# Second dense product in two 256-column halves per weight tile, and the last group's first dense product in pieces of 384 and 128 columns

### Which function is being tuned?

```python
def _moe2_ref(x, w_in, w_out, s, b):      # x 4608 x 512, w_in 512 x 2048, w_out 2048 x 512
    h = x @ w_in                          # first dense product
    r = np.maximum(h, 0.0)
    g = s * (r * r) + b
    return (g @ w_out).astype(np.float32) # second dense product
```

### What does the change do?

In `dense_down` a new helper, `split_mm_halves`, takes the place of `split_mm`: the three matmuls first for columns 0 to 255 of the bank, then for columns 256 to 511. In `dense_up`, for the last group and f > 0, each of the three matmuls is done for tokens 0 to 383 and then 384 to 511, the three of one piece in a row. The experts' products keep `split_mm`.

```diff
@@ -719,6 +719,18 @@
             pe.wait_ge(xa_done, UNITS)
 
 
+            def split_mm_halves(dst, lhs, col, rhs, first_, last_):
+
+                for d0 in (0, DM // 2):
+                    half = slice(d0, d0 + DM // 2)
+                    nc.tensor.matmul(dst[:, half], lhs[0][:, col:col + P], rhs[0][:, half], start=first_ and d0 == 0, stop=False,
+                                     skip_group_check=True)
+                    nc.tensor.matmul(dst[:, half], lhs[0][:, col:col + P], rhs[1][:, half], start=False, stop=False,
+                                     skip_group_check=True)
+                    last = nc.tensor.matmul(dst[:, half], lhs[1][:, col:col + P], rhs[0][:, half], start=False, stop=last_,
+                                            skip_group_check=True)
+                return last
+
             def split_mm(dst, lhs, col, rhs, first_, last_):
 
                 nc.tensor.matmul(dst, lhs[0][:, col:col + P], rhs[0], start=first_, stop=False)
@@ -803,11 +815,14 @@
 
                 pe.wait_ge(rel_done, FB * g + f)
                 hf, col = f // (FB // 2), (f % (FB // 2)) * P
+                cuts = ((0, 384), (384, GW)) if isinstance(g, int) and g == GROUPS - 1 and f > 0 else ((0, GW),)
                 for k_ in range(KD):
                     w = [wbuf[:, hl * PART + (hf * KD + k_) * CH + col:][:, 0:P] for hl in range(2)]
-                    nc.tensor.matmul(ps[:, HFB + f % 2, :], w[0], yT[0][:, k_, :], start=(k_ == 0), stop=False)
-                    nc.tensor.matmul(ps[:, HFB + f % 2, :], w[0], yT[1][:, k_, :], start=False, stop=False)
-                    last = nc.tensor.matmul(ps[:, HFB + f % 2, :], w[1], yT[0][:, k_, :], start=False, stop=(k_ == KD - 1))
+                    for t0, t1 in cuts:
+                        dst = ps[:, HFB + f % 2, t0:t1]
+                        nc.tensor.matmul(dst, w[0], yT[0][:, k_, t0:t1], start=(k_ == 0 and t0 == 0), stop=False, skip_group_check=True)
+                        nc.tensor.matmul(dst, w[0], yT[1][:, k_, t0:t1], start=False, stop=False, skip_group_check=True)
+                        last = nc.tensor.matmul(dst, w[1], yT[0][:, k_, t0:t1], start=False, stop=(k_ == KD - 1), skip_group_check=True)
                 last.then_inc(hf_full, 1)
 
             def dense_down(g, f):
@@ -819,7 +834,7 @@
                     pe.wait_ge(o_dve, 2 * g + 2)
                 rhs = [wbuf[:, WBUF + hl * PART + f * DM:WBUF + hl * PART + (f + 1) * DM] for hl in range(2)]
                 for i in range(GT):
-                    last = split_mm(ps[:, OB + i, :], gT[f % 2], i * P, rhs, f == 0, f == FB - 1)
+                    last = split_mm_halves(ps[:, OB + i, :], gT[f % 2], i * P, rhs, f == 0, f == FB - 1)
                     if f == FB - 1:
                         last.then_inc(o_full, 1)
 
```

### What did one profiled run look like?

The page is one execution under the profiler, slowest core; times in us unless marked ns, Lnnn a source line. Parts: engine busy times, 40 slices in busy tenths (PEclk is TensorE's granted clock), DMA queues, the critical chain, the costliest instruction groups (busy, mean ns, idle before and its releaser), DMA issues.

```text
span 1527.4 us, 24556 instructions
## 1 busy us (share of the span) xinstructions
PE 1452.4 (95%) x8604; PEld 1164.9 (76%) x8605; DVE 476.4 (31%) x855; ACT 474.8 (31%) x961; POOL 422.6 (28%) x279
## 2 busy tenths in 40 slices
PE   6887589999999999989999999999999999999996
PEld 4665468888888888877888888887888888888885
DVE  3786821111111111114332332323323332332321
ACT  5576223333333333322222222222222222222221
POOL 0155673844727826538110010101001010000101
PEclk9998699999999999999999999999999999999998
DMA  9699352423324324342010010101000010000000
GB/s 286 183 303 274 105 166 87 152 82 110 124 74 146 128 78 137 96 138 94 18 42 8 15 42 7 42 14 36 14 15 35 14 43 7 15 28 1 28 0 28
DMA packets 52591, 122.72 MB, mean 80 GB/s; under 512 B 6576, under 2 KB 12720, under 8 KB 52528
## 3 DMA queue, kind: packets, MB, share of 16 engines
q1 hardware_dynamic: 33872, 79.48, 17.3%
q10 hardware_dynamic: 12704, 23.41, 4.8%
q0 software_dynamic: 5952, 18.92, 3.5%
HBM read 90.52 MB, written 31.26 MB: 80 GB/s over the span
## 4 chain that ended last, share of the span: by engine, by line
PE 89%; DMA 4%; DVE 3%; issue 2%; ACT 1%; POOL 1%; ACTq 0%; SPq 0%; DVEq 0%
PE psum L724 18%; PE psum L726 18%; PE psum L725 18%; PE psum L810 9%; PE psum L808 9%; PE psum L809 9%; PE psum L772 2%; DMA q_sb<-in_q_dram 2%; PE psum L559 1%; PE psum L733 1%; PE psum L796 1%; DMA k_sb<-in_k_dram 1%; PE psum L661 1%; PE psum L620 1%; PE psum L674 1%
## 5 line engine op out<-in xcount | busy, mean ns | idle before, releaser
L1399 DVE SCALAR_TENSOR_TENSOR s_r_r<-r_relu,s_col 128x512 f32<-128x512 f32 x144 | 111.9, 777 | 457.4 <-ACT r_relu L1032 457.4
L534 POOL DMA_INDIRECT out_dram<-out_sb,out_row_of_y x36 | 35.9, 997 | 749.9 <-ACT out_sb L1042 741.7
L1032 ACT ACTIVATE r_relu<-psum 128x512 f32<-128x512 f32 x144 | 86.1, 598 | 484.5 <-PE psum L810 480.3
L808 PE MATMUL psum<-yT_hi,weights_split 128*128 128x512 f32 x576 | 228.2, 396 | 3.6 <-issue 2.3
L724 PE MATMUL psum<-weights_split,gT_hi 128*128 128x512 f32 x576 | 230.6, 400 | 0.7 <-POOL weights_split L451 0.4
L810 PE MATMUL psum<-yT_hi,weights_split 128*128 128x512 f32 x576 | 228.1, 396 | 0.4 <-issue 0.4
L809 PE MATMUL psum<-yT_lo,weights_split 128*128 128x512 f32 x576 | 227.7, 395 | 0.0
L726 PE MATMUL psum<-weights_split,gT_lo 128*128 128x512 f32 x576 | 227.6, 395 | 0.0
L725 PE MATMUL psum<-weights_split,gT_hi 128*128 128x512 f32 x576 | 227.6, 395 | 0.0
L449 POOL TENSOR_TENSOR weights_split<-weights_raw,one 128x1024 fp32r<-128x1024 f32 x72 | 139.1, 1932 | 218.0 <-PE psum L726 210.3
L451 POOL TENSOR_TENSOR weights_split<-weights_raw,weights_split 128x1024 fp32r<-128x1024 f32 x72 | 174.9, 2429 | 5.7
(11 more groups left out here) (202 smaller groups left out, 1866.9 us busy)
## 6 DMA issues: line engine op xcount, KB each, us to landing
weights_raw<-in_moe_w_dram SPq DMA_DIRECT2D x64, 512.0 KB, 3.7
y_sorted<-y_slot ACTq DMA_DIRECT2D x39, 256.5 KB, 3.2
x_slot<-x_by_expert ACTq DMA_DIRECT2D x38, 257.0 KB, 2.7
k_sb<-in_k_dram SPq DMA_DIRECT2D x16, 576.0 KB, 7.9
q_sb<-in_q_dram SPq DMA_DIRECT2D x16, 576.0 KB, 9.9
v_sb<-in_v_dram SPq DMA_DIRECT2D x48, 192.0 KB, 6.3
y_tile<-y_sorted SPq DMA_DIRECT2D x32, 256.5 KB, 2.6
weights_raw<-in_moe_w_in_dram SPq DMA_DIRECT2D x8, 512.0 KB, 4.0
```

The costliest lines, as they stand in the source:

```text
L808: nc.tensor.matmul(ps[:, HFB + f % 2, :], w[0], yT[0][:, k_, :], start=(k_ == 0), stop=False)
L1032: nc.scalar.activation(rel[:], ps[:, HFB + par, :], ACT.Relu).then_inc(rel_done, 1)
L1399: nc.vector.scalar_tensor_tensor(sq[par][:], rel[:], s_col[:], rel[:], ALU.mult, ALU.mult).then_inc(sq_done, 1)
```

### How long did it take before?

| what | value |
|---|---|
| time, median of 2 runs | 1533.22 us (1529.39 to 1537.04) |
| span of the profiled execution | 1527.4 us |
| PE busy | 1452.4 us (95%), 8604 matmuls |
| PEld (weight loads) busy | 1164.9 us (76%), 8605 loads |
| DVE, ACT, POOL busy | 31%, 31%, 28% |
| mean granted TensorE clock | 0.980 |
| chain that ended last, PE's share | 89% |
| of it L724, L725, L726 | 18% each |
| of it L808, L809, L810 | 9% each |

### Did it help?

Run time went up by 1.6%.

| what | before | after |
|---|---|---|
| time, median of 2 runs | 1533.22 us | 1557.1 us (1556.01 to 1558.18) |
| ratio to before | | 1.0163, 95% interval [1.0112, 1.0214] |
| span of the profiled execution | 1527.4 us | 1554.2 us |
| PE busy, matmuls | 1452.4 us, 8604 | 1477.1 us, 10512 |
| PEld busy, loads | 1164.9 us, 8605 | 1276.2 us, 10513 |

The account below looks back on a forecast made before the run. The prediction took TensorE alone to bound the dense stage, with all added matmuls and loads on the path. 35 us for the second product's halves and 12 us for the last group's pieces gave 1533 + 47 = 1580 us, range 1545 to 1612.

Parts of the forecast that it names:

- TensorE sets the pace, and each matmul brings its load: Dense stage: TensorE alone sets the pace, busy 747.38 of 748 us; each matmul brings its own weight load.
- A load holds up the next matmul for about 0.11 us: Dense stage: a weight load holds the array's input for about 0.11 us, whatever its displayed 188 ns.
- Each matmul pays an estimated 20 ns whatever its width: Second product: each matmul pays 20 ns whatever its width, so 1728 added matmuls cost 35 us.
- The pieces cost 60 to 75 ns for each pair: Last group's first product: 384 and 128 columns together cost 60 to 75 ns more than one matmul, 180 times, 12 us.
- The dearer case: Short pieces stream more slowly than wide ones; the narrowest cut at a quarter of the speed would add 20 us.
- The strongest way to the other side: Second product: the 20 ns shrink with width, two halves cost one whole; only the last group's 12 us remain, 1545 us.

### Why was the prediction right in its direction and wrong in its sum?

**The outcome.** The change made the kernel 1.6% slower, 24 us in the medians and 25.8 us in the dense stage, from three causes of nearly equal size: with the second product in halves but for the block ahead of the loop's branch, and the first product whole, the stage grew by 9.3 us; halves in that block alone, 48 extra matmuls, cost 7.1 us; the pieces of 384 and 128 columns alone cost 9.9 us. Nothing gives time back, as TensorE already set the pace alone (busy for 747.38 of 748 us before).

**TensorE sets the pace, and each matmul brings its load.** This held. In the stage after it was busy for 767.84 of 774 us at the same granted clock, 1.00, and matmuls and loads doubled together in the second product, 576 to 1152 on a line.

**A load holds up the next matmul for about 0.11 us, not for the 188 ns that the profile shows.** This held: behind a first 128-column matmul the next starts come about 0.111 us apart, and so do the weight loads. The Trainium skill, in "TensorE: Matmul & The Clock Gate", section "LDWEIGHTS (loading the stationary operand)", puts a load at the number of its columns over 1.2 in ns, an estimate of 107 ns here. The trace agrees, with 0.111 us.

**Each matmul pays an estimated 20 ns whatever its width, so that 1728 more cost 35 us.** This is the step that failed. It rested on a column taking one cycle of 2.4 GHz, so that 213 of the 233 ns were columns and the rest a fixed cost; one width alone had been looked at, and nothing in the rows showed the cycle. The widths after tell it apart: with the load out of the way the next start comes after 0.233 us at 512 columns, 0.176 at 384 and 0.058 at 128, which is 0.45 to 0.46 ns a column and leaves next to nothing fixed. By that a half costs 0.117 us and just covers the load. A block of 24 halves took 2.87 us, 0.119 us a half, against 2.81 for 12 whole matmuls, 5 ns for each extra matmul and not 20, and the term is 9.3 us and not 35. Why those 5 ns remain, when 0.117 is above 0.111, no run settles. The Trainium skill, in "TensorE: Matmul & The Clock Gate", section "Back-to-back issue gap", gives N / 2.4 + 2.5 ns for the isolated gap of matmuls, an estimate of 216 ns at 512 columns and 109 at 256, and about 131 ns at 512 columns for a stream of weight loads and matmuls in pairs, which is what runs here. The traces have 233 and 119 ns, which is neither, and the measurement decides.

**The pieces cost 60 to 75 ns for each pair, 12 us.** Right in kind, a little high: the load's 0.111 us under a matmul that streams for 0.058 us is 53 ns a pair, and with the pieces alone the stage grew by 9.9 us. Cut at 320 and 192 columns instead, the same number of matmuls cost 4.8 us, where the load less the stream of 192 columns (0.111 - 0.088 us, 180 times) makes 4.1. The dearer case, that narrow pieces stream more slowly, did not occur.

**What the sum left out.** The three turns of the loop over the groups, where TensorE now waits 6.1 us with nothing to run; before it waited 0.4 us. It is not the longer loop: with 12 whole matmuls in the one block ahead of the branch, and halves in all the others, the wait fell to 0.4 us, and with halves in that block alone it was 5.8 us. Each turn costs about 2.3 us. What TensorE waits for there is its instructions, as the trace's timing has it: at each turn a 16 KB transfer runs on the queue that the profile names "instruction", and in the nine turns that stall, three in each of the kernels with halves there, the first matmul starts 1.5 to 1.7 us after it landed. With whole matmuls ahead of the branch some 3.0 us of work is left when the transfer starts, enough to cover it; with halves it is about 1.0 us or less. That a fixed number of queued matmuls lasts half as long in halves would explain this, and is inferred. The Trainium skill gives the engine's queue as 64 deep ("TensorE: Matmul & The Clock Gate", table of specifications); by that, 32 matmuls with their loads would be 7.5 us of work before, and 24 halves with 8 whole ones 4.7 us after, an estimate of 2.8 us less at each turn. The trace has some 2.0 us less, and no run here shows the depth itself.

**The strongest way to the other side** was that the 20 ns are part of the streaming and only the last group's pieces remain, 1545 us. That is nearly what the matmuls did; the turns, which no term of the sum held, and the 5 ns for each extra matmul brought the time to 1557 us. That the time lies inside the range of 1545 to 1612 us is owed to the range's width and not to the sum: the halves and the pieces by themselves (9.3 and 9.9 us) would have made some 1552 us, and that the last 7 us, from a place that the prediction did not look at, moved the time towards 1580 is luck. With 24 us instead of 47 the ratio is 1.016, and as its interval reaches from 1.011 to 1.021, more than 2%, to which the prediction gave 0.75, is neither shown nor ruled out.

### What carries over to other kernels?

A fixed cost for an instruction can't be read from one width; take it from two in the same trace, or keep the claim as wide as it is. A matmul that was split cost little here as long as each part streamed for longer than the next weight load took, and the difference to that load as soon as it didn't. Look at the instructions just ahead of a loop's branch by themselves, and at the queue that brings instructions: work cut into short instructions there was paid for at every turn, and one block left whole at that place took 6.8 us off the dense stage of a kernel otherwise the same.

### What did the runs show of the hardware?

- Matmuls of fp32r operands stream 0.45 to 0.46 ns a column at a granted clock of 1.00 (0.058 us at 128 columns, 0.176 at 384, 0.233 at 512), with a fixed part of a few ns at most: 256-column halves took 0.119 us. A 128-column weight load beside them sets a floor of 0.111 us.
- Behind a loop's branch TensorE can stand still twice, at once (1.3 to 1.9 us) and again after exactly 11 matmuls of the new turn (0.2 to 0.9 us); whether it does hangs on how long the last queued instructions before the branch run.
- At each of these turns a 16 KB transfer runs on the instruction queue for about 1 us, and a second 3 to 4 us after the first began. With too little work left, the first matmul came 1.5 to 1.7 us after the first landing, and the twelfth 1.3 to 1.5 us after the second.
